# Gated linear attention and two MLPs on one core: the two heads of a pair take halves of the matmul array in turn

### What does this kernel compute?

```python
def _attn_ref(q, k, v, f_logit):
    f = 1.0 / (1.0 + np.exp(-f_logit))
    for t in range(S):
        state = f[:, :, t, :, None] * state + np.einsum('bhd,bhe->bhde', k[:, :, t], v[:, :, t])
        y[:, :, t] = np.einsum('bhd,bhde->bhe', q[:, :, t], state)

def reference(...):
    x = attn_out.transpose(0, 2, 1, 3).reshape(B, S, H * D)      # 4 x 768 x 384
    xn = (x - mean(x)) / sqrt(var(x) + 1e-6) * g_ln
    x = x + relu(xn @ w_ch1) @ w_ch2                             # 384 -> 1536 -> 384
    h = relu(x.transpose(0, 2, 1) @ w_tok1) @ w_tok2             # 768 -> 256 -> 768
    u = x + h.transpose(0, 2, 1)
    return u + relu(u @ m_ch1) @ m_ch2
```

### Which lines change?

One copy of the queries is loaded and multiplied instead of two padded ones. The score matmuls of a head take its 48 rows alone, so the two heads use the two halves of the array's rows. In the state and product stages, whose outputs lie on two halves of the columns, the two heads take turns chunk by chunk. The part of the product that reads the state uses 48 rows and 48 columns. The two score stages of an item become one, with one wait on TensorE and one signal for both heads, so an item block has 20 stages instead of 24, and they are spread anew over the same steps.

```diff
-        out += [("keys", m), ("score", m, 0), ("score", m, 1)]
+        out += [("keys", m), ("score", m)]
...
-            qs = sb("qs", [ROWS, LR, 2, HT], scope=scope)
+            qs = sb("qs", [ROWS, LR, HT], scope=scope)
...
-                sy.wait_ge(s_ones, 4)
-                for j, (lo, hi) in enumerate(HEADS):
-                    engine.dma_start(qs[lo:hi, i, j, :], q_t[b, p, lo:hi, t]).then_inc(s_kqv[i], 16)
+                engine.dma_start(qs[:, i, :], q_t[b, p, :, t]).then_inc(s_kqv[i], 16)
...
-                engine.tensor_tensor(qs[:, i, :, :], qs[:, i, :, :],
-                                     fs[:, i, :].unsqueeze(1).broadcast_to([ROWS, 2, HT]), ALU.mult).then_inc(s_qd)
+                engine.tensor_tensor(qs[:, i, :], qs[:, i, :], fs[:, i, :], ALU.mult).then_inc(s_qd)
...
                     if what[0] == "score":
-                        j = what[2]
-                        slot = (2 * m + j) % AR
-                        ve.wait_ge(s_score, 2 * m + j + 1)
+                        ve.wait_ge(s_score, m + 1)
...
-                        engine.tensor_tensor(
-                            scores[:, slot, :, :], ring[1 + j][:, 0:HT].rearrange("p (c t) -> p c t", c=HC),
-                            mask[:, :].unsqueeze(1).broadcast_to([P, HC, CH]), ALU.mult).then_inc(s_masked)
-                        if ahead and j == 0:
+                        for j in range(2):
+                            engine.tensor_tensor(
+                                scores[:, (2 * m + j) % AR, :, :],
+                                ring[1 + j][:, 0:HT].rearrange("p (c t) -> p c t", c=HC),
+                                mask[:, :].unsqueeze(1).broadcast_to([P, HC, CH]), ALU.mult).then_inc(s_masked)
+                        if ahead:
                             decay(ahead)
-                        if ahead and j == 1:
                             inverse(ahead, 0)
                             inverse(ahead, 1)
...
-                        if j == 0 and m:
+                        if m:
                             te.wait_ge(s_sums, n_sums(m - 1))
-                        if j == 1 and m:
                             te.wait_ge(s_x, products_before(m))
                         for c in range(HC):
                             cols = slice(c * CH, (c + 1) * CH)
-                            t = engine.matmul(ring[1 + j][:, cols], ks[:, i, cols], qs[:, i, j, cols],
-                                              start=True, stop=True)
+                            for j, (lo, hi) in enumerate(HEADS):
+                                t = engine.matmul(ring[1 + j][:, cols], ks[lo:hi, i, cols], qs[lo:hi, i, cols],
+                                                  start=True, stop=True)
...
-                        for j in range(2):
-                            rows = slice(0, ROW_B) if j == 0 else slice(ROW_B, ROWS)
-                            for c in range(chunks):
+                        for c in range(chunks):
+                            for j, rows in enumerate((slice(0, ROW_B), slice(ROW_B, ROWS))):
                                 t = engine.matmul(ring[1][rows, c * D:(c + 1) * D], k_tok[:, m % 2, c, rows],
                                                   vs[:, i, c, j * D:(j + 1) * D], start=True, stop=True)
...
-                        for j, (lo, hi) in enumerate(HEADS):
-                            slot = (2 * m + j) % AR
-                            vlo, vhi = (0, ROW_B) if j == 0 else (D, PW)
-                            for c in range(HC):
+                        for c in range(HC):
+                            for j, (lo, hi) in enumerate(HEADS):
+                                vlo, vhi = (0, ROW_B) if j == 0 else (D, PW)
                                 engine.matmul(ring[0][lo:lo + vhi - vlo, c * CH:(c + 1) * CH], vs[:, i, c, vlo:vhi],
-                                              scores[:, slot, c, :], start=c == 0, stop=c == HC - 1,
+                                              scores[:, (2 * m + j) % AR, c, :], start=c == 0, stop=c == HC - 1,
                                               skip_group_check=True)
-                            te.wait_ge(s_state, m + 1)
-                            for c in range(HC):
-                                if g := h * HC + c:
-                                    t = engine.matmul(ring[0][lo:hi, c * CH:(c + 1) * CH], state[:, p, g - 1, :],
-                                                      qs[:, i, j, c * CH:(c + 1) * CH], start=False,
+                        te.wait_ge(s_state, m + 1)
+                        for c in range(HC):
+                            if g := h * HC + c:
+                                for lo, hi in HEADS:
+                                    t = engine.matmul(ring[0][lo:hi, c * CH:(c + 1) * CH], state[lo:hi, p, g - 1, :],
+                                                      qs[lo:hi, i, c * CH:(c + 1) * CH], start=False,
                                                       stop=c == HC - 1, skip_group_check=True)
```

More of the change, by code:

```diff
@@ L365, in decay_queries @@
                 po.wait_ge(s_decay, HC * (m + 1))
-                po.wait_ge(s_kqv[i], 64 * (m // LR + 1))
-                engine.tensor_tensor(qs[:, i, :, :], qs[:, i, :, :],
-                                     fs[:, i, :].unsqueeze(1).broadcast_to([ROWS, 2, HT]), ALU.mult).then_inc(s_qd)
+                po.wait_ge(s_kqv[i], 48 * (m // LR + 1))
+                engine.tensor_tensor(qs[:, i, :], qs[:, i, :], fs[:, i, :], ALU.mult).then_inc(s_qd)
             def stages(at, extra=()):
                 for s, what in enumerate(at):
-                    if what[0] == "score" and what[2] == 0 and what[1] + 2 < ITEMS:
+                    if what[0] == "score" and what[1] + 2 < ITEMS:
                         decay_queries(what[1] + 2)
@@ L379, in power @@
                 po.wait_ge(s_var, r * HALVES + n + 1)
-                po.wait_ge(s_ones, 4)
+                po.wait_ge(s_ones, 3)
                 engine.tensor_tensor(rstd[:, b, cs], rstd[:, b, cs], half[:, cs], ALU.pow).then_inc(s_rstd)
@@ L399, in block1 @@
                     split_weight(r, g)
-            for dst, value in ((least[:, :], DECAY_MIN), (half[:, :], -0.5), (worst[:, :], 0.0), (qs[:, :, :, :], 0.0)):
+            for dst, value in ((least[:, :], DECAY_MIN), (half[:, :], -0.5), (worst[:, :], 0.0)):
                 engine.memset(dst, value).then_inc(s_ones)
@@ L404, in _ @@
             decay_queries(1)
-            stages(attention_stages(0), {3: 0, 7: 1, 11: 2, 15: 3})
+            stages(attention_stages(0), {2: 0, 5: 1, 9: 2, 13: 3})
             block1(0)
@@ L449, in stages @@
                                           ring[0][:, 0:chunks * ROWS], ACT.Copy).then_inc(s_k_tok)
-                    if what[0] == "score" and what[2] == 0 and m + 2 < ITEMS:
+                    if what[0] == "score" and m + 2 < ITEMS:
                         gate(m + 2)
@@ L567, in decay @@
                 ve.wait_ge(s_gate, m + 1)
-                ve.wait_ge(s_ones, 4)
+                ve.wait_ge(s_ones, 3)
                 for c in range(HC):
@@ L583, in decay_keys @@
                 ve.wait_ge(s_inv, HC * (m + 1))
-                ve.wait_ge(s_kqv[i], 64 * (m // LR + 1))
+                ve.wait_ge(s_kqv[i], 48 * (m // LR + 1))
                 engine.tensor_reduce(worst[0:ROWS, m:m + 1], inv[:, m % 2, CH - 1:HT:CH], AX_X, ALU.max).then_inc(s_worst)
@@ L844, in stages @@
                         te.wait_ge(s_k_tok, m + 1)
-                        te.wait_ge(s_kqv[i], 64 * (m // LR + 1))
+                        te.wait_ge(s_kqv[i], 48 * (m // LR + 1))
                         te.wait_ge(s_masked, 2 * m + 1)
-                        for j in range(2):
-                            rows = slice(0, ROW_B) if j == 0 else slice(ROW_B, ROWS)
-                            for c in range(chunks):
+                        for c in range(chunks):
+                            for j, rows in enumerate((slice(0, ROW_B), slice(ROW_B, ROWS))):
                                 t = engine.matmul(ring[1][rows, c * D:(c + 1) * D], k_tok[:, m % 2, c, rows],
```

### Where does the old version spend its time?

The page is one execution under the profiler, slowest core; times in us unless marked ns, Lnnn a source line. Parts: engine busy times, 40 slices in busy tenths (PEclk is TensorE's granted clock), DMA queues, the critical chain, the costliest instruction groups (busy, mean ns, idle before and its releaser), DMA issues.

```text
span 906.9 us, 13103 instructions
## 1 busy us (share of the span) xinstructions
PE 845.8 (93%) x5472; PEld 816.7 (90%) x5472; DVE 431.1 (48%) x858; ACT 208.0 (23%) x415; POOL 123.5 (14%) x63
## 2 busy tenths in 40 slices
PE   2659999999999999999999968999999999999997
PEld 2549899999999999999999967989999999999996
DVE  6866676664765747657332277522232222322221
ACT  2312222221222222222122253122112121211210
POOL 4523321110202112112001154000000000000000
PEclk9859999999999999999999988999999999999999
DMA  6350211111112121221000221000000000000000
GB/s 188 99 154 30 80 35 30 57 29 58 35 53 57 30 57 29 58 64 64 1 1 1 70 73 67 1 1 1 27 27 1 27 1 27 27 1 27 1 27 30
DMA packets 34259, 37.23 MB, mean 41 GB/s; under 512 B 15761, under 2 KB 33169, under 8 KB 34193
## 3 DMA queue, kind: packets, MB, share of 16 engines
q1 hardware_dynamic: 34192, 36.32, 13.2%
HBM read 31.59 MB, written 4.72 MB: 40 GB/s over the span
## 4 chain that ended last, share of the span: by engine, by line
PE 87%; DVE 4%; issue 2%; POOL 2%; DMA 2%; ACT 1%; SPq 1%; POOLq 0%
PE bank L934 12%; PE bank L919 11%; PE bank L921 11%; PE bank L920 11%; PE bank L936 11%; PE bank L935 11%; PE bank L839 4%; PE bank L861 4%; PE bank L867 3%; DVE xs_lo L699 2%; PE bank L907 2%; PE bank L876 1%; PE bank L850 1%; DMA fs<-in_f_t 1%; PE bank L979 1%
## 5 line engine op out<-in xcount | busy, mean ns | idle before, releaser
L680 DVE SCALAR_TENSOR_TENSOR hid_lo<-bank,hid_hi 128x384 fp32r<-128x384 f32 x192 | 107.0, 557 | 355.0 <-ACT hid_hi L482 355.0
L934 PE MATMUL bank<-w_hi,hid_hi 128*128 128x384 f32 x576 | 200.1, 347 | 0.0
L919 PE MATMUL bank<-act_hi,w_hi 128*128 128x384 f32 x576 | 197.5, 343 | 2.5 <-DVE act_lo L672 1.4
L482 ACT ACTIVATE hid_hi<-bank 128x384 fp32r<-128x384 f32 x192 | 94.4, 492 | 443.0 <-PE bank L921 443.0
L921 PE MATMUL bank<-act_hi,w_lo 128*128 128x384 f32 x576 | 193.9, 337 | 0.0
L920 PE MATMUL bank<-act_lo,w_hi 128*128 128x384 f32 x576 | 193.5, 336 | 0.0
L936 PE MATMUL bank<-w_hi,hid_lo 128*128 128x384 f32 x576 | 193.2, 335 | 0.0
L935 PE MATMUL bank<-w_lo,hid_hi 128*128 128x384 f32 x576 | 192.8, 335 | 0.0
L934 PEld LDWEIGHTS bank<-w_hi,hid_hi 128*128 128x128 f32 x576 | 108.3, 188 | 4.1 <-issue 3.7
L919 PEld LDWEIGHTS bank<-act_hi,w_hi 128*128 128x128 f32 x576 | 109.0, 189 | 3.2 <-DVE act_lo L672 1.7
L920 PEld LDWEIGHTS bank<-act_lo,w_hi 128*128 128x128 f32 x576 | 109.0, 189 | 0.0
(11 more groups left out here) (66 smaller groups left out, 727.7 us busy)
## 6 DMA issues: line engine op xcount, KB each, us to landing
fs<-in_f_t SPq DMA_DIRECT2D x32, 168.0 KB, 2.4
ks<-in_k_t SPq DMA_DIRECT2D x32, 168.0 KB, 2.5
qs<-in_q_t SPq DMA_DIRECT2D x64, 72.0 KB, 2.4
vs<-in_v_n SPq DMA_DIRECT2D x32, 144.0 KB, 2.5
stage<-in_w_ch SPq DMA_DIRECT2D x6, 768.0 KB, 4.8
stage<-in_m_ch SPq DMA_DIRECT2D x6, 768.0 KB, 4.4
out<-o_sb SPq DMA_DIRECT2D x24, 192.0 KB, 2.0
stage<-in_w_tok SPq DMA_DIRECT2D x2, 768.0 KB, 6.4
```

The lines of the kernel that those rows point to most:

```text
L482: engine.activation(hid_hi[:, t % HID, :], src[:, 0:HT], ACT.Relu).then_inc(s_hid_hi)
L680: engine.scalar_tensor_tensor(hid_lo[:, t % HID, :], src, 0.0, hid_hi[:, t % HID, :].bitcast(F32), ALU.max, ALU.subtract).then_inc(s_hid)
L919: engine.matmul(pb[:, 0:HT], w1_hi[:, k, cols], hi, start=k == 0, stop=False)
L934: engine.matmul(dst, hid_hi[:, i, cols], w2_hi[:, f, :], start=f == 0, stop=False)
```

### How fast was the old version?

| what | before |
|---|---|
| time, median of 3 runs (lowest to highest) | 908.88 us (908.8 to 909.45) |
| profiled execution, its own time | 908.86 us |
| its span | 906.9 us |
| granted TensorE clock, mean | 0.973 |
| PE busy | 845.8 us (93%) |
| DVE busy | 431.1 us (48%) |
| ACT busy | 208.0 us (23%) |
| POOL busy | 123.5 us (14%) |
| PE on the chain that ended last | 87% |

### What was expected?

TensorE was taken to bound the kernel from 110 to 490 us. Savings of 1.4 us an item over 28 items gave 39 - 9 - 4 + 4 = 30 us, so 879 us, 862 to 899 in 8 of 10 cases.

### Faster or slower?

Change in run time: -3.3%.

| what | before | after |
|---|---|---|
| time, median of 4 runs | 909.16 us | 879.71 us |
| ratio after to before, 95% interval | | 0.967 (0.9647 to 0.9693) |
| span of the profiled execution | 906.9 us | 877.3 us |
| PE busy | 845.8 us | 810.9 us |
| POOL busy | 123.5 us | 89.1 us |

A forecast was written before the change was run, and what follows sets the result against it.

The forecast's parts named there:

- the state matmuls: State matmuls of an item in the TensorE-bound part: their saving was counted at nothing.
- TensorE sets the pace there: From 110 to 490 us: TensorE busy 98.84 of 100 us, so shortening its work shortens the kernel without new waits.
- The product loses 0.7 us an item: Product stage: column halves already overlap partly; with heads in turn it needs 0.70 + 0.45 us, losing about 0.7.
- The score loses 0.7 us an item: Score stage, 112 rows before: two row halves lose another 0.7 us an item if they overlap as column halves do.
- The first score and its state now share a step, 9 us: In six blocks of twenty stages: state matmuls wait for the mask, 1.5 us each, costing 9 us.
- Changes between whole, halved and quartered array, 0.15 us an item, 4 us: TensorE in each attention item: switching between whole, halved and quartered array costs 0.15 us, 4 us in all.
- The start gives back 4 us: Latency-bound start: shorter scores and the halved query multiply give back about 4 us.
- The feared slower outcome: Attention items: no row-half overlap, four array-emptying switches of 0.25 us, plus mask waits and later VectorE work: about 918 us; slower 0.08.

### Why was the prediction right?

The main cause of the measured gain is that the two heads' matmuls in the product run on the two column halves of TensorE at the same time: given to the kernel before alone, turns of the heads in the product took it from 910.78 to 887.43 us, 23 of the 29 us that the whole change gained (909.16 to 879.71). Row halves in the score stage, tried alone, gave 9 us (910.6 to 901.57). The losses are a new wait for the mask and the changes of TensorE between the whole array, halves and quarters (a quarter is the state part of the product, on 48 rows and 48 columns).

In the stretch where the attention shares TensorE with the first MLP, the parts add up: turns in the product -23.0 us, turns in the score -9.2, the quarters +3.1 (372.0 us without them, 375.1 with), the new mask waits +3.6 (371.5 without most of them). The sum is -25.5; measured is 400.7 to 375.1, so -25.6. The match is good to about 1 us, not to 0.1: the state matmuls, which the forecast counted at nothing and whose turns were not tried alone, fell from 0.55 us (251.46 to 252.01) to 0.48 (261.51 to 261.99) in items of a sequence's first half, which is about 1 us in all.

- TensorE sets the pace there, so what it saves is kept: right. It saved 31 us of busy time, of which 5.6 became idle time.
- The product loses 0.7 us an item because column halves already overlap in the trace: right, in size with some luck. With its quarters it went from 1.93 to 1.37 us in items of a sequence's first half (20 records) and from 2.37 to 1.59 in those of the second (24 records), 0.69 on average. The item read for the forecast is one of the first half and lost 0.56.
- The score loses 0.7 us an item if row halves overlap as column halves do: they do overlap, but less than half of the 0.7 us was left. This is the mis-sized term: 28 items of 0.7, so 19.6 us, were forecast, and 9.2 measured. In the kernel before, one score run of an item took 0.76 us (259.62 to 260.38) and the other 0.60, so both took 1.36, with a record every 0.11 us. The shorter one:

```profile
255.50 0.45 PE L826 MATMUL bank<-ident,ks 112*128 112x112 f32 x3
255.78 0.85 PE L839 MATMUL bank<-qs,ks 112*128 112x128 f32 x6
256.38 0.42 PE L934 MATMUL bank<-w_hi,hid_hi 128*128 128x384 f32 x1
```

In the kernel after, two records start together, and from the second pair on a pair follows every 0.11 us. Timeline views that begin later and later show it, each without the records that have ended by then:

```profile
252.84 0.72 PE L835 MATMUL bank<-qs,ks 48*128 48x128 f32 x10
252.95 0.61 PE L835 MATMUL bank<-qs,ks 48*128 48x128 f32 x8
253.06 0.50 PE L835 MATMUL bank<-qs,ks 48*128 48x128 f32 x6
253.17 0.39 PE L835 MATMUL bank<-qs,ks 48*128 48x128 f32 x4
```

So the second head's records add no time of their own, and six pairs would take 0.67 us. What is lost lies where TensorE changes to row halves and back. The first pair (252.62) is 0.21 us ahead of the second, and the last pair (253.28) as much ahead of the next MLP record (253.49), so the stage takes 0.87 us. The step from the key transposes to the scores grew from 0.28 to 0.38 us. And the change to the product's column halves, before a part of the 0.76 us (the last score record starts 0.21 us ahead of the product), now stands between MLP matmuls and the product (256.55 to 256.82, 0.27 us, where MLP records are 0.17 apart). That is 0.20 + 0.10 + 0.10 us of 0.69, which leaves about 0.3 us an item. Turns are only a part of the gain: with one head's scores after the other's on row halves, the stage took 1.19 us.

- The first score and its state now share a step, 9 us: the place was right, the size too large. The seven waits were 0.9 us at most, not 1.5, since the vector engine was nearly free when the scores ended (in the one at 108.55 us the mask began 0.2 us after them); 5.9 us in all, against 0.2 before, of which an empty stage that parted the two won back 3.6.
- Changes between whole, halved and quartered array, 0.15 us an item, 4 us: too low. The 0.4 us just told are such changes, and the quarters took another 3.1 us (375.1 us of stretch against 372.0 with the state part on column halves), so it is about 0.5 us an item.
- The start gives back 4 us: right in size (62.91 to 58.88), wrong in its first reason. With two padded copies kept, turns and shorter scores left the start at 63.0 us, so the 4 us belong to the single copy. In the trace of before, clearing the two copies holds up the first query load, and the first key multiply takes 1.75 us while the doubled query multiply (6.95 to 8.75 us) runs beside it; the other 31 key multiplies of that kernel, with none beside them, take 0.55. Timeline of all engines, before:

```profile
0.96 2.66 POOL L402 MEMSET qs<- 112x3072 f32 x1
3.65 0.78 SPq L292 DMA_DIRECT2D qs<-in_q_t  x2
6.95 1.80 POOL L367 TENSOR_TENSOR qs<-qs,fs 112x768 f32<-112x768 f32 x1 [3.33 <-DMA vs<-in_v_n]
7.41 1.75 DVE L586 TENSOR_TENSOR ks<-ks,inv 112x384 f32<-112x384 f32 x1
```

The same of after:

```profile
1.66 0.42 SPq L290 DMA_DIRECT2D qs<-in_q_t  x1
5.29 0.99 POOL L365 TENSOR_TENSOR qs<-qs,fs 112x384 f32<-112x384 f32 x1 [4.27 <-DMA vs<-in_v_n]
7.29 0.55 DVE L583 TENSOR_TENSOR ks<-ks,inv 112x384 f32<-112x384 f32 x1
```

The first query load is issued at 1.66 instead of 3.65 us, and the key multiply takes 0.55 instead of 1.75 us. These rows explain 1.3 us of the start (TensorE's first record moved from 9.22 to 7.89), nearly all of it by the shorter key multiply; the cause of the other 2.7 us is not shown.

The total of 879 us against 879.71 thus rests on errors that cancelled. The row halves in the scores were set at 19.6 us and gave 9.2, 10.4 too high, because the changes to halves and back took the rest. Against that the cost of the waits was set 5.4 us too high (9 against 3.6), that of the other changes 0.9 (4 against 3.1 for the quarters), and the product without its quarters 3.4 us too low in its gain (19.6 against 23.0). The feared slower outcome, row halves without overlap and four changes of 0.25 us in each item, did not come: the row halves overlap, the changes cost about half of that, and each product goes only once from halves to quarters. Where it goes three times, with one head's product after the other's, the kernel took 926.25 us.

### What carries over to other kernels?

Before packing two small matmuls into halves of the array, look in the trace for places where they already overlap: the gain is only what is still serial there, and it is read from the start of a stage to the start of the next, the step into it included. Count each change between the whole array, halves and quarters against it: in the scores here the changes took 0.4 of 0.69 us. Put matmuls that are to overlap next to each other, alternate the halves, and keep all matmuls of one kind of tile together; a quarter between two halves cost more than all that the halves had gained. When two stages become one, look which stage is now its neighbour: the step it shares with a reader of its result decides what wait is new.

### What did the runs show of the hardware?

TensorE overlapped the two halves without turns too, as rows (1.19 us for twelve score records on row halves head after head, 1.36 on all rows) and as columns. In the kernel before, records even start out of the program's order: the program has all of head 0's state part ahead of head 1's score part, and the timeline of PE shows one of the latter (L861, 128*48) ahead of the fourth of the former:

```profile
319.36 0.49 PE L867 MATMUL bank<-qs,state 112*48 112x128 f32 x3
319.59 0.31 PE L861 MATMUL bank<-scores,vs 128*48 128x128 f32 x1
319.69 0.27 PE L867 MATMUL bank<-qs,state 112*48 112x128 f32 x1
```

The Trainium skill, TensorEngine Tiling (Array Packing), section Key Properties, says that tiles work independently of each other; these rows agree for two column halves, and the kernel with quarters between halves in its product (3.15 us, no overlap) shows the limit, tiles of one kind. Its section Theoretical Speedup gives up to 2 times for halves; here it was 1.36 / 0.87 = 1.6 for the scores and 2.37 / 1.46 = 1.6 for the product. Within a stage a pair of records takes the 0.11 us of a single one; in the scores the changes to halves and back make the difference to 2, and in the product a part of the records overlapped before.

The granted clock of the profile did not tell the whole of the start. After the change it reads 1.00 up to 58.88 us, yet twelve score records took 1.65 us at 8.65 and 0.94 at 252.62; before, it read 0.80 up to 62.91 us. TensorE stood still in that stretch for more than half of the time in both kernels. The first six transposes of the MLP, which come right after that stretch, took 1.90 us in both, at 62.91 us under a granted clock of 0.50 (1.2 GHz) and at 58.88 under 1.00 (2.4 GHz). So the granted clock on the page is not what tells these records apart, and the shorter start is not a matter of it: with two copies of the queries, the state part on column halves and 1.00 throughout, the start took 63.0 us. What set their length was not tried.
